# Transposing attention probabilities on VectorE and GpSimd instead of TensorE, from the third chunk on

**Profiler page.** The page is one execution under the profiler, slowest core; times in us unless marked ns, Lnnn a source line. Parts: engine busy times, 40 slices in busy tenths (PEclk is TensorE's granted clock), DMA queues, the critical chain, the costliest instruction groups (busy, mean ns, idle before and its releaser), DMA issues.

```text
span 884.6 us, 12739 instructions
## 1 busy us (share of the span) xinstructions
PE 869.9 (98%) x5058; PEld 718.4 (81%) x5058; DVE 423.8 (48%) x754; ACT 363.8 (41%) x845; POOL 87.7 (10%) x70
## 2 busy tenths in 40 slices
PE   8899999999999999999999999999999999999998
PEld 5788877787877877888888888888888888888897
DVE  5566544435444445433223644454445445544554
ACT  5676443334343433333444533343334334333443
POOL 3664000000000000001444300000000000000000
PEclk9999999999999999999999999999999999999999
DMA  6566111112112202004333400020002000200010
GB/s 219 186 202 215 39 51 51 64 37 86 53 51 67 70 26 64 1 15 146 102 95 86 129 1 1 1 95 1 1 1 96 0 1 1 72 0 1 1 48 25
DMA packets 29850, 53.05 MB, mean 60 GB/s; under 512 B 2528, under 2 KB 5984, under 8 KB 29792
## 3 DMA queue, kind: packets, MB, share of 16 engines
q1 hardware_dynamic: 29792, 52.24, 18.6%
HBM read 42.80 MB, written 9.44 MB: 59 GB/s over the span
## 4 chain that ended last, share of the span: by engine, by line
PE 95%; DVE 2%; ACT 1%; issue 1%; DMA 1%; POOL 0%; SPq 0%; DVEq 0%
PE h_ps L365 44%; PE y_ps L390 22%; PE y_ps L384 22%; PE st_ps L303 2%; PE st_ps L286 2%; PE st_ps L292 2%; ACT probs L493 1%; PE st_ps L422 1%; DMA qk_sb<-qk 1%; DVE probs L656 0%; POOL w_lo L267 0%; DVE g_raw L686 0%; PE y_ps L303 0%; DVE probs L634 0%; DVE g_lo L708 0%
## 5 line engine op out<-in xcount | busy, mean ns | idle before, releaser
L365 PE MATMUL h_ps<-x_hi,w_hi 128*128 128x512 f32 (+1 forms) x640 | 240.4, 376 | 0.0
L365 PE MATMUL h_ps<-x_lo,w_hi 128*128 128x512 f32 (+1 forms) x640 | 236.0, 369 | 0.0
L365 PE MATMUL h_ps<-x_hi,w_lo 128*128 128x512 f32 (+1 forms) x640 | 235.7, 368 | 0.0
L708 DVE TENSOR_TENSOR g_lo<-g_raw,g_hi 128x512 fp32r<-128x512 f32 (+1 forms) x160 | 106.0, 663 | 84.0 <-ACT g_hi L539 84.0
L365 PEld LDWEIGHTS h_ps<-x_hi,w_hi 128*128 128x128 f32 x640 | 120.8, 189 | 23.0 <-issue 2.6
L539 ACT ACTIVATE g_hi<-g_raw 128x512 fp32r<-128x512 f32 (+1 forms) x160 | 94.2, 589 | 107.1 <-DVE g_raw L686 56.0
L365 PEld LDWEIGHTS h_ps<-x_lo,w_hi 128*128 128x128 f32 x640 | 120.7, 189 | 20.4
L365 PEld LDWEIGHTS h_ps<-x_hi,w_lo 128*128 128x128 f32 x640 | 120.9, 189 | 19.6
L267 POOL TENSOR_TENSOR w_lo<-w_raw,w_hi 128x512 fp32r<-128x512 f32 x64 | 85.4, 1356 | 405.0 <-ACT w_hi L481 399.2
L686 DVE TENSOR_TENSOR g_raw<-h_ps,act_in 128x512 f32<-128x512 f32 (+1 forms) x80 | 51.0, 637 | 146.7 <-ACT act_in L518 145.4
L384 PE MATMUL y_ps<-g_hi,w_hi 128*128 128x512 f32 (+1 forms) x320 | 121.0, 378 | 0.1
(11 more groups left out here) (63 smaller groups left out, 789.0 us busy)
## 6 DMA issues: line engine op xcount, KB each, us to landing
qk_sb<-qk SPq DMA_DIRECT2D x36, 288.0 KB, 3.2
v_sb<-values SPq DMA_DIRECT2D x36, 256.0 KB, 2.8
w_raw<-w_in SPq DMA_DIRECT2D x32, 256.0 KB, 2.7
w_raw<-w_out SPq DMA_DIRECT2D x32, 256.0 KB, 2.9
layer_out<-y_out SPq DMA_DIRECT2D x4, 1024.0 KB, 6.1
x_raw<-layer_out SPq DMA_DIRECT2D x4, 1024.0 KB, 7.4
out<-y_out SPq DMA_DIRECT2D x4, 1024.0 KB, 5.0
mask_sb<-mask SPq DMA_DIRECT2D x4, 256.0 KB, 3.1
```

The source lines that it names most:

```text
L365: mm = pe.matmul(h_ps[:, j % 2, 0:width], w[:, j, cols], x[:, kt, 0:width], start=kt == 0 and a == 0, stop=kt == KT - 1 and a == 2)
L708: dve.tensor_tensor(g_lo[:, j % GR, 0:width], g_raw[:, j % 2, 0:width], g_hi[:, j % GR, 0:width].bitcast(F32), ALU.subtract).then_inc(g_re ...
```

**Timings so far.**

- median of 3 runs: 886.25 us (885.87 to 886.33)
- profiled execution: 886.43 us, span 884.6 us
- TensorE matmul busy: 869.9 us (98%)
- VectorE busy: 423.8 us (48%)
- ScalarE busy: 363.8 us (41%)
- GpSimd busy: 87.7 us (10%)
- chain that ended last: PE 95%, DVE 2%, ACT 1%, issue 1%, DMA 1%
- window 200 to 290 us: PE 90.00, DVE 41.06, ACT 35.00, POOL 0.00 us busy; granted clock 1.00
- DVE L656 (probs<-probs,row_inv), 34 of them: 691 min, 692 median, 1645 ns max

**Computes.**

```python
def _attn_ref(q, k, v) -> np.ndarray:      # q, k, v: (4, 8, 576, 64) float32
    B, H, S, D = q.shape
    window = 64
    scale = 1.0 / np.sqrt(D)
    scores = scale * np.matmul(q, k.transpose(0, 1, 3, 2))
    pos = np.arange(S)
    rel = pos[:, None] - pos[None, :]
    mask = (rel >= 0) & (rel < window)
    scores = np.where(mask, scores, -1000000000.0)
    scores = scores - np.max(scores, axis=-1, keepdims=True)
    attn = np.exp(scores)
    attn = attn / (np.sum(attn, axis=-1, keepdims=True) + 1e-09)
    return np.matmul(attn, v).astype(np.float32)

def _moe_ref(x, w_in, w_out):              # (2304, 512) x (512, 2048) x (2048, 512)
    h = x @ w_in
    g = np.maximum(0.01 * h, h)
    return (g @ w_out).astype(np.float32)

def _moe2_ref(x, w_in, w_out):             # the same sizes
    h = x @ w_in
    g = h * np.cos(h)
    return (g @ w_out).astype(np.float32)

def reference(...):
    attn_out = _attn_ref(**attn_kwargs)
    x = np.ascontiguousarray(attn_out.transpose(0, 2, 1, 3)).reshape(B * S, H * D)
    x = _moe_ref(x=x, **moe_kwargs)
    return _moe2_ref(x=x, **moe2_kwargs)
```

**Patch.** For chunks 2, 3 and 4, pairs 0 to 6 (21 pairs), TensorE no longer transposes the probabilities and ScalarE no longer copies them. VectorE transposes every 32x32 block in place of the block, into the probs place two further on, right behind the normalisation. GpSimd then puts the blocks where they belong in probsT with 16 copies (4 x 4 block positions, each 32 partitions and 4 x 32 elements), once the previous pair's values have been multiplied. The values of the pair wait for these copies, and so does VectorE's mask of the pair two further on, which overwrites the place that the copies read. The last pair of a chunk keeps the old way.

```diff
--- before.py
+++ after.py
@@ -62,6 +62,21 @@
 def pair(c, p):
 
     return p if isinstance(c, int) and c == 0 else PAIRS * c + p - PAIRS + PAIRS0
+
+
+def by_blocks(c, p):
+
+    return c >= 2 and p < PAIRS - 1
+
+
+def blocks_before(c, p):
+
+    return sum(by_blocks(b, k) for b in range(c) for k in range(PAIRS)) + p if c >= 2 else 0
+
+
+def tensor_before(c, p):
+
+    return pair(c, p) - blocks_before(c, p)
 
 
 def tokens(n):
@@ -137,6 +152,8 @@
         probs_done = sem("probs_done")
         pool_probs_done = sem("pool_probs_done")
         transposed = sem("transposed")
+        blocks_done = sem("blocks_done")
+        moved = sem("moved")
         probsT_done = sem("probsT_done")
         pv_done = sem("pv_done")
         o_copied = sem("o_copied")
@@ -266,12 +283,30 @@
                     pool.wait_ge(w_hi_done, u - ON_DVE + 1)
                 pool.tensor_tensor(lo, w_raw[:, u % WSTAGES, :], hi.bitcast(F32), ALU.subtract).then_inc(w_ready, 1)
 
+            def move_blocks(c, p):
+
+                g = pair(c, p)
+                pool.wait_ge(blocks_done, blocks_before(c, p) + 1)
+                pool.wait_ge(pv_done, g)
+                source = probs[:, (p + 2) % PRING, :].rearrange("q (t k) -> q t k", t=4)
+                target = probsT[:].rearrange("k (t q) -> k t q", t=4)
+                for i in range(4):
+                    for j in range(4):
+                        last = pool.tensor_copy(target[32 * j:32 * j + 32, :, 32 * i:32 * i + 32],
+                                                source[32 * i:32 * i + 32, :, 32 * j:32 * j + 32])
+                last.then_inc(moved, 1)
+
             for p in range(2):
                 pool.wait_ge(inv_done, p + 1)
                 rows = probs[:, p, :].rearrange("p (a k) -> p a k", a=4)
                 inverse = bass.AP(tensor=row_inv, offset=4 * p, ap=[[4 * PRING, P], [1, 4], [0, P]])
                 pool.tensor_tensor(rows, rows, inverse, ALU.mult).then_inc(pool_probs_done, 1)
-            for u in range(4 * FT):
+            for u in range(2 * FT):
+                split_half(u)
+            for c in range(2, N1):
+                for p in range(PAIRS - 1):
+                    move_blocks(c, p)
+            for u in range(2 * FT, 4 * FT):
                 split_half(u)
 
         @block.tensor
@@ -313,7 +348,7 @@
                         pe.wait_ge(x_ready, KT)
                     else:
                         pe.wait_ge(o_copied, pair(c, 0) - PAIRS0)
-                    pe.wait_ge(probsT_done, pair(c, 0))
+                    pe.wait_ge(probsT_done, tensor_before(c, 0))
                 score_tiles(p, st_ps)
 
             def normalised(c, p):
@@ -331,7 +366,10 @@
 
             def values(c, p):
                 g = pair(c, p)
-                pe.wait_ge(probsT_done, g + 1)
+                if by_blocks(c, p):
+                    pe.wait_ge(moved, blocks_before(c, p) + 1)
+                else:
+                    pe.wait_ge(probsT_done, tensor_before(c, p) + 1)
                 pe.wait_ge(v_in[p % VRING], 16 * (2 * c + p // VRING))
                 pe.wait_ge(scores_read, pair(c, min(p + 2, PAIRS)))
                 if g > PAIRS0:
@@ -345,7 +383,7 @@
                         values(c, p - 2)
                     if p < PAIRS:
                         scores(c, p)
-                if r == 4 and 1 <= p < PAIRS:
+                if r == 4 and 1 <= p < PAIRS and not by_blocks(c, p - 1):
                     transposes(c, p - 1)
                 if k == PAIRS * STEP + 3:
                     transposes(c, PAIRS - 1)
@@ -495,14 +533,14 @@
 
             def copy_transposed(c, p, st):
                 g = pair(c, p)
-                act.wait_ge(transposed, g + 1)
+                act.wait_ge(transposed, tensor_before(c, p) + 1)
                 if not is_first(g):
                     act.wait_ge(pv_done, g)
                 act.activation(probsT[:], st[:, 1, :], ACT.Copy).then_inc(probsT_done, 1)
 
             def attention(c, k):
                 p, r = k // STEP, k % STEP
-                if r == 4 and 1 <= p < PAIRS:
+                if r == 4 and 1 <= p < PAIRS and not by_blocks(c, p - 1):
                     copy_transposed(c, p - 1, st_ps)
                 if r == 4 and p < PAIRS:
                     exps(c, p)
@@ -622,13 +660,30 @@
 
         @block.vector
         def _(dve):
+            def place_free(c, p):
+
+                before = [(b, k) for b in range(c + 1) for k in range(PAIRS0 if b == 0 else PAIRS)][:pair(c, p)]
+                four, two = before[-PRING], before[-2]
+                if not by_blocks(*four):
+                    dve.wait_ge(transposed, tensor_before(*four) + 1)
+                if by_blocks(*two):
+                    dve.wait_ge(moved, blocks_before(*two) + 1)
+
+            def transpose_blocks(c, p):
+
+                g = pair(c, p)
+                dve.wait_ge(probs_done, g - 1)
+                if p < 2:
+                    dve.wait_ge(transposed, tensor_before(c, 0) - 1 + p)
+                dve.transpose(probs[:, (p + 2) % PRING, :], probs[:, p % PRING, :]).then_inc(blocks_done, 1)
+
             def scale_mask(c, p, st):
                 g = pair(c, p)
                 if p == 0:
                     dve.wait_ge(mask_in, 16 * (c + 1))
                 dve.wait_ge(scores_done, g + 1)
                 if not is_first(c):
-                    dve.wait_ge(transposed, g - PRING + 1)
+                    place_free(c, p)
                 t = 0 if is_first(c) else 2 * (p % 2)
                 seen = bass.AP(tensor=mask_sb, offset=P * t, ap=[[WIDE, P], [0, 2], [1, PAIR]])
                 dve.scalar_tensor_tensor(out=probs[:, p % PRING, :].rearrange("p (h k) -> p h k", h=2),
@@ -672,6 +727,8 @@
                 if r == 8 and p < PAIRS:
                     invert(c, p)
                     normalise(c, p)
+                    if by_blocks(c, p):
+                        transpose_blocks(c, p)
                 if k == PAIRS * STEP + 10:
                     copy_o(c, PAIRS - 1, st_ps)
```

**Forecast.** TensorE was taken to bound the kernel where attention for chunks 2 to 4 is woven into the first layer. 886.25 less 9.4 us for transposes gave 876.9, put at 877.3 for small waits; range 874.5 to 888.

**Outcome.** New time over old: 0.9889, so faster.

| | before | after |
|---|---|---|
| median | 886.29 us (885.87 to 886.33) | 876.17 us (875.77 to 877.41) |
| ratio | | 0.9889, 95% interval 0.9877 to 0.9900 |
| profiled execution | 886.43 us, span 884.6 us | 876.55 us, span 874.4 us |

The kernel became 10.1 us faster. First the head of the page after, with the busy time, share and number of instructions of each engine. TensorE has 84 matmuls fewer (5058 to 4974) and stays at 98%; GpSimd's busy time more than doubles; VectorE gains 16 us.

A forecast was written before the change was run, and what follows sets the result against it.

The forecast's parts named there:

- That TensorE bounds these stretches: Where attention for chunks 2 to 4 is woven into the first layer, TensorE is busy 90 of 90 us and bounds the kernel.
- The size of the gain: Removing four transposes from TensorE's stream for each of 21 pairs saves 0.45 us a pair, 9.4 us in all.
- The extra 0.4 us that was put on top for small waits: The sum of 876.9 us was raised to 877.3 for a few small waits.
- ScalarE's copy of 0.60 us: ScalarE's copy for each pair goes too; it lies off the path.
- VectorE's added instruction: One instruction a pair over 512 elements, about 0.7 us, off the path as VectorE is busy 48% of the time.
- The expected slowing of VectorE beside GpSimd: VectorE's two-input instructions run slower beside GpSimd (they reach 1645 ns at the start), but inside their slack.
- GpSimd's 16 copies: Each pair's copies take 5.5 to 7 us: 0.34 us a copy plus at most 0.1 for a start.
- Their room: Between the previous pair's values and TensorE's next values, GpSimd has some 8.3 us, 0.52 us a copy.
- it should just fit: GpSimd's copies of 5.5 to 7 us a pair just fit in some 8.3 us before TensorE's next values.
- The way to the other side: Copies cost 0.68 us, 16 take 10.9, 2.6 over the room; TensorE stands still 54 us, about 931 us; slower 0.18.

**Why the prediction was right.**

**The main cause.** Four TensorE transposes for each of 21 pairs left a stream that TensorE fills without a gap. In the trace the period of a pair fell from 10.10 to 9.61 us, and 21 x 0.48 is the 10.1 us that the kernel gained (886.29 to 876.17 us, ratio 0.9889, interval 0.9877 to 0.9900). With the transposes put back and all else left as changed the kernel took 886.37 us; with VectorE's and GpSimd's new work left out as well, 875.94 us. So the removal is worth the whole gain, and the added work costs nothing that these runs resolve.

**That TensorE bounds these stretches** was right: it is busy for 90.00 of 90 us before and after, and holds 95% of the chain that ended last in both.

**The size of the gain** was forecast at 0.45 us a pair, 9.4 us in all, read from the step across one group in the trace before; measured were 0.48 and 10.1. The 0.03 between them lie behind the matmuls that were looked at: in the trace before, the five steps that follow take 1.16 us (262.60 to 263.76) and the next five 1.13 (263.76 to 264.89), and the period of a pair holds them all.

```profile
263.76 0.39 PE L384 MATMUL y_ps<-g_hi,w_hi 128*128 128x512 f32 x1
...
264.89 0.39 PE L384 MATMUL y_ps<-g_lo,w_hi 128*128 128x512 f32 x1
```

Most of the 0.48 is the price of the transposes themselves: with each group done three times over the kernel took 904.42 us, 0.107 us for each further transpose. At that price the four take 0.43 us, and only about 0.05 is left for the break in the stream. The extra 0.4 us that was put on top for small waits did not come. The time landed 1.1 us below the forecast of 877.3 for these two reasons, the 0.03 us a pair and the 0.4.

**That ScalarE's copy of 0.60 us is off the path** was right: the kernel that had its transposes back but not this copy was as slow as the one before (886.37 against 886.37 us).

**VectorE's added instruction** was put at 0.7 us by its neighbour; it took 0.711. The expected slowing of VectorE beside GpSimd came, but small: the normalisation went from 691 to 750 ns in the mean, and the low parts of the hidden tiles stayed at 690. Neither reached TensorE.

**GpSimd's 16 copies** were put at 5.5 to 7 us a pair; they took 5.22 to 6.08. The price was scaled by elements from an instruction with two inputs and four times the size. No run tests that scaling, so that it came near is in part luck. **Their room** was put at 8.3 us from a pair period of about 9; the true one is the period of 9.61 less 0.83, 8.8 us. The period was guessed, and could have been read from two groups of values in the trace before (10.10, less what the transposes take). So "it should just fit" was too careful: 2.8 us are left between the end of a set of 6.02 us and the next values. With 22 copies instead of 16 the pairs inside a chunk still had the period of 9.61 us; only the first pairs of chunks 3 and 4 came late, by 0.65 us each, as their room starts at VectorE's transposition and is 8.1 us wide. That room the prediction had not looked at, and it is the narrower one: 2.1 us are left in it behind a set of 5.95. The kernel with 22 copies took 877.48 us.

**The way to the other side** was the right one to name, at the wrong price. It was argued that copies of 0.68 us would not fit and would give 931 us. A copy took 0.29 us. But with the 16 copies done twice, 11.3 to 11.8 us a pair, the kernel took 941.41 us in its one run, TensorE waited for GpSimd ahead of the values, and GpSimd made up 23% of the chain that ended last. So the gain holds by the margin in this room alone.

**What to carry to other kernels.**

Where one engine's stream is full, count what leaves it by the period of the repeating unit, read from start to start, and not by the instructions' own durations: a transpose shown as 0.27 us cost the stream 0.107. Work moved to an idle engine was free here as long as it fitted between two uses, and beyond that it cost the excess. So work out the room before it and after it for the first unit of a stage as well as for the middle ones. Then the time of the slow engine doesn't matter: the changed kernel spends over 5 us of GpSimd and 0.7 us of VectorE a pair to save 0.48 of TensorE.

**What the runs showed of the hardware.**

A GpSimd copy of 32 partitions x 128 elements took 287 ns, except where VectorE ran an instruction with two inputs in SBUF. Of the changed kernel's 336 copies, the 288 that met neither the low parts of the hidden tiles (L765) nor the normalisation (L711) took 280 to 293 ns. GpSimd's copies of two sets of the changed kernel (minimum, median, maximum ns), and VectorE's instructions at the end of the second:

```profile
L295 POOL COPY probsT<-probs x16: 283/287/293, 252.9 to 257.8; 32x128 f32<-32x128 f32 x16
```

```profile
L295 POOL COPY probsT<-probs x16: 283/288/722, 262.5 to 268.2; 32x128 f32<-32x128 f32 x16
```

```profile
264.68 0.68 DVE L765 TENSOR_TENSOR g_lo<-g_raw,g_hi 128x512 fp32r<-128x512 f32 x1
...
266.57 0.80 DVE L711 TENSOR_TENSOR probs<-probs,row_inv 128x512 f32<-128x512 f32 x1
```

The first set met no such instruction; two VectorE instructions with one of their two inputs in PSUM (L689 at 253.41, L743 at 257.02) ran beside it without effect. In the second, the copy that started at 264.8 under L765 took 722 ns, and the one that started at 266.9 under L711 took 652, while L711 itself took 0.80 us instead of 0.69. The 0.8 us between sets of 6.02 and 5.22 us are these two copies. The Trainium skill, "GPSIMD Engine Reference", section 8 (Key points), says that GpSimd shares its SBUF interfaces with VectorE and contends with VectorE instructions that read two SBUF inputs; this trace agrees. What it adds is the size: about 0.4 us for each meeting, paid mostly by the GpSimd copy (0.44 and 0.37 us here).

Waits of TensorE can cost more than their length, as its granted clock can fall behind them. In the kernel with GpSimd's copies of each pair done twice TensorE stood idle for up to 3.5 us ahead of the values, and the granted clock fell to 0.50 several times. In the changed kernel it stayed at 1.00 between 105 and 370 us. After one idle time of 2.87 us the 16 matmuls of a pair's values spread over 1.12 us instead of 0.69, at a granted clock of 0.51:

```profile
261.43 1.12 PE L343 MATMUL st_ps<-probsT,v_sb 128*64 128x64 f32 x16 [2.87 <-POOL probsT L297]
```

```profile
261.43:262.55 1.12, 1.12 (x20) 1.00 (x21) 0.00 (x0) 0.00 (x0) 0.00 (x0) 0.51 0.00 0
```

This is the lower of the clock's two levels, 1.2 instead of 2.4 GHz. The length of the wait alone does not tell: after idle times of 3.20 and 2.87 us ahead of two other pairs' values (116.35 and 141.09) these took 0.69 us. The Trainium skill, "TensorE: Matmul & The Clock Gate", Part 1, names these two states and calls the lower one the state of an idle engine; the trace agrees in that the low rows shown here stand behind idle times of 1.89 and 2.87 us.

What the low clock cost shows best where TensorE had no wait. Two stretches of 7.45 us took 8.98 and 9.04, 3.1 us together. Where the values took 1.12 us, GpSimd's next set of copies began 1.32 instead of 0.88 us after the set before, 0.44 us later, and that happened four times. By these rows about 5 of the 65 us that this kernel lost against the changed one are the clock's, and the rest is waiting for the copies.
